# VectorE follows the list of units, logits' units included, in the attention stage of a routed-experts kernel

## The diff under test

VectorE's main loop goes over places of the list. In turn u it takes the maximum of unit u + 1, the mask of unit u (with `sums_inv` as before at tile 4) and in pair 15 the inverse sum of unit u - 2, each only if that unit is a step. `max_tile`, `mask_tile`, `sums_inv` and `last_sum_inv` themselves, the other engines and all waits are as they were. `behind(g)` is the place of step g plus one.

```diff
--- before.py
+++ after.py
@@ -619,16 +619,18 @@
             dve.wait_ge(s_et, 1)
             V.tensor_copy(emb_t[:].rearrange("p k e -> p (k e)"), o_ps[1][:, 0:KC * EXPERTS]).then_inc(s_emb_t, 1)
             max_tile(0, 0)
-            for g in range(STEPS):
-                if g + 1 < STEPS:
-                    max_tile(UNIT_OF[STEP, g + 1], g + 1)
-                mask_tile(UNIT_OF[STEP, g], g)
-                if g >= TILES and g % TILES == 4:
-                    sums_inv(g // TILES - 1)
-                if g - 2 >= LAST:
-                    last_sum_inv(g - 2)
-            last_sum_inv(STEPS - 2)
-            last_sum_inv(STEPS - 1)
+            for u in range(behind(STEPS - 1) + 2):
+                what, g = UNITS[u + 1]
+                if what == STEP:
+                    max_tile(u + 1, g)
+                what, g = UNITS[u]
+                if what == STEP:
+                    mask_tile(u, g)
+                    if g >= TILES and g % TILES == 4:
+                        sums_inv(g // TILES - 1)
+                what, g = UNITS[u - 2]
+                if u >= 2 and what == STEP and g >= LAST:
+                    last_sum_inv(g)
             dve.wait_ge(s_o_sb, UNIT_OF[LOGITS, HEADS_4_5] + 1)
             V.tensor_tensor(part[:, 0, :, :], part[:, 0, :, :], part[:, 1, :, :], ALU.add).then_inc(s_part, 1)
             dve.wait_ge(s_part, 1)
```

## The program it belongs to

```python
scores = scale * np.matmul(q, k.transpose(0, 1, 3, 2))
thresh = np.max(scores, axis=-1, keepdims=True) - tau
scores = np.where(scores >= thresh, scores, -1000000000.0)
attn = np.exp(scores - np.max(scores, axis=-1, keepdims=True))
attn = attn / (np.sum(attn, axis=-1, keepdims=True) + 1e-09)
x = np.matmul(attn, v)                   # all heads side by side: (2304, 512)
logits = xn @ en.T / tau_moe             # rows of x and of expert_emb, scaled to length 1
expert_idx = np.argmax(logits, axis=1)
```

## The kernel as it stood

| | us |
|---|---|
| median of 3 runs (1233.66 to 1237.53) | 1236.66 |
| profiled execution, its own time | 1248.58 |
| its span | 1246.7 |
| TensorE busy | 1152.2 (92%) |
| TensorE weight loads | 1055.1 (85%) |
| VectorE busy | 551.9 (44%) |
| ScalarE busy | 508.5 (41%) |
| GpSimd busy | 245.1 (20%) |
| mean granted TensorE clock | 0.953 of full |

### Its profile

The page is one execution under the profiler, slowest core; times in us unless marked ns, Lnnn a source line. Parts: engine busy times, 40 slices in busy tenths (PEclk is TensorE's granted clock), DMA queues, the critical chain, the costliest instruction groups (busy, mean ns, idle before and its releaser), DMA issues. The chain is left out here.

```text
span 1246.7 us, 19312 instructions
## 1 busy us (share of the span) xinstructions
PE 1152.2 (92%) x6837; PEld 1055.1 (85%) x6838; DVE 551.9 (44%) x910; ACT 508.5 (41%) x900; POOL 245.1 (20%) x185
## 2 busy tenths in 40 slices
PE   5999999877879788999999993999999999999997
PEld 5999999877779776788888873899999999999996
DVE  6777777544544344645454242422232222323221
ACT  5676877556554344444444242212121121212211
POOL 2434354421321002111111111303003030010000
PEclk9999999899995769999999996999999999999999
DMA  4222232601101043636543333201001010000000
GB/s 153 94 95 94 95 126 97 226 13 51 52 1 58 1 154 117 228 121 232 188 159 115 127 106 103 79 7 51 1 1 52 1 51 0 5 20 0 26 1 25
DMA packets 35687, 97.36 MB, mean 78 GB/s; under 512 B 2968, under 2 KB 5272, under 8 KB 35616
## 3 DMA queue, kind: packets, MB, share of 16 engines
q1 hardware_dynamic: 28880, 74.88, 17.2%
q0 software_dynamic: 6560, 21.50, 5.1%
q10 hardware_dynamic: 176, 0.02, 0.0%
HBM read 79.61 MB, written 16.78 MB: 77 GB/s over the span
## 5 line engine op out<-in xcount | busy, mean ns | idle before, releaser
L367 PE MATMUL o_ps<-v_in,prob_t 128*128 128x66 f32 (+1 forms) x1440 | 194.4, 286 | 0.0
L367 PEld LDWEIGHTS o_ps<-v_in,prob_t 128*128 128x128 f32 x1440 | 189.4, 208 | 0.7 <-ACT prob_t L423 0.7
L545 DVE TENSOR_REDUCE neg_max<-scores 128x1 f32<-128x576 f32 x144 | 109.1, 758 | 165.1 <-PE scores L330 165.1
L423 ACT ACTIVATE prob_t<-scores 128x640 f32<-128x640 f32 (+3 forms) x164 | 112.9, 689 | 127.1 <-PE scores L340 114.6
L1438 DVE TENSOR_TENSOR act_in<-gp,sig 128x384 f32<-128x384 f32 x72 | 40.2, 558 | 276.6 <-ACT sig L1384 276.6
L1384 ACT ACTIVATE sig<-gp 128x384 f32<-128x384 f32 x72 | 35.3, 491 | 280.9 <-PE vp L1329 280.9
L340 PE MATMUL scores<-ident,prob 128*128 128x128 f32 x720 | 110.0, 286 | 39.1 <-DVE prob L557 39.1
L340 PEld LDWEIGHTS scores<-ident,prob 128*128 128x128 f32 x720 | 88.3, 147 | 45.3 <-DVE prob L557 45.3
L557 DVE SCALAR_TENSOR_TENSOR prob<-scores,thresh,expo 128x576 f32<-128x576 f32 x144 | 116.3, 808 | 2.5 <-ACT expo L416 2.5
L330 PE MATMUL scores<-kt_hi,qt 128*128 128x288 f32 x320 | 108.5, 354 | 6.9 <-DVE kt_lo L617 3.0
L416 ACT ACTIVATE expo<-scores,neg_max 128x576 f32<-128x576 f32 x144 | 107.1, 744 | 3.8 <-DVE neg_max L545 3.8
(11 more groups left out here) (201 smaller groups left out, 2159.6 us busy)
## 6 DMA issues: line engine op xcount, KB each, us to landing
stage<-in_moe_w SPq DMA_DIRECT2D x18, 1024.0 KB, 5.6
stage_more<-in_moe_w SPq DMA_DIRECT2D x14, 1024.0 KB, 7.6
q_raw<-in_q SPq DMA_DIRECT2D x16, 640.0 KB, 5.0
k_raw<-in_k SPq DMA_DIRECT2D x16, 576.0 KB, 3.8
ys<-y_out POOLq DMA_DIRECT2D x21, 256.0 KB, 2.3
v_in<-in_v SPq DMA_DIRECT2D x16, 330.0 KB, 3.0
stage<-in_moe_w_val SPq DMA_DIRECT2D x3, 1024.0 KB, 5.9
x_rows<-x_sb SPq DMA_DIRECT2D x1, 2304.0 KB, 9.1
```

What stands on the lines that cost most here:

```text
L367: last = nc.tensor.matmul(dst, prob_t[:, u % 3, 128 * c:128 * (c + 1)], src, start=(c == 0), stop=(c == KEY_CHUNKS - 1))
L423: nc.scalar.activation(prob_t[:, u % 3, 0:cols], scores[u % 3][:].rearrange("p a c -> p (a c)")[:, 0:cols], ACT.Copy).then_inc(s_pt_sb, 1)
L545: V.tensor_reduce(neg_max[:, t:t + 1], scores[u % 3][:, :, 0:HALF], mybir.AxisListType.XY, ALU.max, negate=True).then_inc(s_max, 1)
```

## Measured

Change in run time: -4.2%.

The changed kernel takes 1186.0 us in the median of 4 runs (1183.7 to 1189.0), against 1237.1 us before (1233.7 to 1242.8): a ratio of 0.958, 95% interval 0.954 to 0.963, 51 us less. The forecast was 1182 us with a range of 1166 to 1208. Its profiled execution took 1188.04 us, with a span of 1186.1 us, against 1248.58 and 1246.7 us.

A forecast was written before the change was run, and what follows sets the result against it. TensorE was taken as the bound everywhere, losing much only in 228:452 to waits for VectorE's mask. Terms 31.0 + 1.7 + 22 = 54.7 us gave 1182 us in the median, range 1166 to 1208 us.

The forecast's parts named there:

- The long waits: Pairs 10 to 15: TensorE's 17 waits of 1.82 us for the mask before transposes go, 31.0 us removed.
- some 7 us of waits for the mask: 14 waits of 0.48 us, two units behind a logits' unit, stay because the order there is unchanged.
- The copy's waits in pair 15: Two TensorE waits for ScalarE's copy, held by late reciprocals of the inverse sums, go: 1.7 us.
- The pair's sums: Addition at tile 4, now ahead of maximum(5) and GpSimd's subtraction, is no longer stretched from 1.60 us; taken as 0.
- The bound of 8 us: If the tile 4 addition stayed stretched: up to 1.60 us ahead of maximum(5) in five pairs.
- The clock: Attention stage, 78 us at 1.2 GHz: work returning to 2.4 GHz saves 22 us, two thirds of the 32.5 us upper end.
- The rule that the prediction names from the Trainium skill: By it the stage's waits do not cause the clock's falls, the clock stays as it is, clock term 0.
- the rival that the rule gives: Clock does not come back, as much time at 1.2 GHz as now: gain 32.7 us, 1204 us; chance 0.20.
- half of the waits back: Half the waits return under another name through late ScalarE exponential or copy: gain about 16, 1221 us; chance 0.04.
- no effect: mask(L-1), of the step ahead of a logits' unit, waits as before for something hidden: 1237 us; chance 0.02.
- a lasting slow clock: TensorE stays at 1.2 GHz through the stage: 61 us slower, 1298 us; chance 0.02.
- the two clock cases: TensorE's clock as before, 1204 us, chance 0.20; or at 2.4 GHz throughout, 1171 us, chance 0.12.

The follow-up runs named there:

- experiment 7: Experiment 1's kernel with the pair's row sums also ahead of the maximum where a logits' unit follows; inverse sums still late: 1195.6 us, ratio 0.964.
- experiment 2: Kernel before with only pair 15's inverse sums moved to the turn two units behind; maxima and masks as before: 1232.8 us, ratio 0.995.
- experiment 6: Experiment 1's kernel with five unread products ahead of the scores that wait at pair 15's logits' units: 1199.1 us, ratio 0.965.
- experiment 1: Kernel before with only the mask put ahead of the next maximum where a logits' unit follows: 1200.3 us, ratio 0.969.
- experiment 8: Changed kernel with the pair's row sums put back behind the next step's maximum: 1186.6 us, ratio 0.960.
- experiment 3: Kernel before with three unread TensorE products in each of the 17 long waits, mask no sooner: 1226.9 us, ratio 0.989.
- experiment 4: Kernel before with seven unread products instead of three in each of the 17 long waits: 1227.7 us, ratio 0.988.
- experiment 5: Kernel before with the mask ahead of the maximum at only 9 of 17 logits' units: 1230.1 us, ratio 0.993.
- the kernel before again: Kernel before, unchanged, profiled for one more execution: 1241.25 us.

## Looking back

### Why the prediction was right

**The long waits: 31.0 us forecast.** Right. None of 1.82 us is left, and where the forecast had some 7 us of waits for the mask there are 7.7: there are 17 short ones, three more than before, since the clock no longer hides any. With the copy's waits the forecast was 32.7 us; idle time fell by 31.5. One detail was off: the mask does not start right behind the one before it but 0.18 us later, with the end of its exponential. It still ends 1.8 us before TensorE's scores do (240.84 against 242.65), the margin that was forecast.

**The copy's waits in pair 15: 1.7 us.** Right as waits, too small as a price. Left out of the change (experiment 7 against the full change) this part costs 9 us, and alone (experiment 2) it gains 6. In a kernel with a fast clock two waits of 1.42 us stand there, not 1.42 and 0.24; that makes 2.8 us, and the idle times of experiment 7 and the changed kernel, 12.9 and 10.0, say about the same. The rest is busy time at the slow clock (13.6 against 3.6 and 7.0 us slow). For the waits as its cause speaks that pair 15 has 0.0 to 0.5 us of slow time in the five profiles with mask and inverse sums both early, and 10.6 to 31.5 us in the seven with the inverse sums late and nothing in their waits. Against it speaks experiment 6, where the waits were filled and pair 15 still had 17.2 us. So that the waits themselves bring it is not shown.

**The pair's sums: 0.** Right, since they did move ahead of GpSimd's subtraction and take 0.16 us. The bound of 8 us for the case that they stay stretched was of the right kind: experiments 1 and 8 had just that, at 0.9 to 1.1 us a pair, 3 us of idle time in experiment 8, and an upper group of runs 9 to 12 us slower than the others. The prediction gave this case no price through the clock.

**The clock: 22 us of at most 32.5.** Between the two profiles it gave 34.5 us of busy time, above the upper end. In the medians, 51.1 - 31.5 leaves some 20 us for it. Both are true: the profiled execution of before had 78 us of slow time, another one 48. The forecast took its price from one execution and by luck took two thirds of it. That the main cause is TensorE's rest in the long waits is shown by experiments 3 and 4: more work in them, the falls of pairs 10 to 14 all but gone, and the time fell by 12 and 15 us. That half of the waits would bring half of it did not hold (experiment 5). The rule that the prediction names from the Trainium skill ("TensorE: Matmul & The Clock Gate", section "Why this matters for your kernels") ties a fall to idle gaps that are longer than any wait here. It does not hold in this case: TensorE's longest wait in the stage was 1.82 us, the clock fell eight times, and once those waits were gone the kernel took 1186 us and not the 1204 of the rival that the rule gives. Nor do the rows show a size of wait that parts falls from no falls: waits of 1.16 us had none behind them in 228:395 of experiment 3, while three waits of 0.9 us did in experiment 6, and one of 0.48 us in the changed kernel.

**The sum.** 54.7 us forecast, 51.1 measured in the medians. For the profiled executions 1193.9 us were forecast and 1188.0 measured. The start of the stage, 5 us later, was in no term; it comes from the clock's first rise and is scatter, so it was luck that it offset 5 of the 12.5 us by which the clock gave more between the profiles than was forecast. The rivals (half of the waits back, no effect, a lasting slow clock) have nothing in the profile; the two clock cases bracket it.

### What to carry to other kernels

An engine that works through its queue in order must issue first what the bounding engine wants first. If an operation that is ready stands behind one whose input the bounding engine has only just issued, each such place costs the whole chain: look at what ended the idle time of the instruction ahead of the late one. The order is a local matter: one more place behind each logits' unit gained 8 us in the same way, the same rule in every turn lost 6 of them. And price a rest of TensorE twice, once as a wait and once through its clock, but take the second price from several executions.

### What the runs showed of the hardware

How late the clock first rises. Busy time of TensorE in 10:30, and one step's values there, in the kernel before:

```profile
10.00:30.00 20.00, 15.26 (x111) 14.31 (x111) 15.13 (x26) 12.82 (x22) 7.30 (x3) 1.00 0.31 115
```

```profile
20.22 1.23 PE L367 MATMUL o_ps<-v_in,prob_t 128*128 128x66 f32 x10
```

in the changed one:

```profile
10.00:30.00 20.00, 15.35 (x68) 14.46 (x68) 11.64 (x20) 8.83 (x14) 5.16 (x2) 1.00 0.31 113
```

```profile
21.67 2.24 PE L367 MATMUL o_ps<-v_in,prob_t 128*128 128x66 f32 x10
```

and in the kernel before again:

```profile
10.00:30.00 20.00, 15.35 (x74) 14.63 (x74) 12.68 (x21) 9.92 (x16) 5.12 (x2) 0.75 0.31 116
```

The first two lines print a clock of 1.00, but for the changed kernel that is no reading. The trace's record of its clock begins at 31.4 us, with the rise to 1.00, and the view takes a time without a record for full speed. The durations show the slow clock: the changed kernel did 68 products where the kernel before did 111, and the values of a step took 2.24 us, as they do at 1.2 GHz, instead of 1.23. In the third profile the record begins at 16.6 us and has 0.50 from 20.0 to 30.2. So TensorE came to its lasting fast clock at 31.4 us in one execution, at 30.2 and at 16.7 us in others, with the same instructions and the same waits up to there. Over all fourteen profiles that time lies between 16.6 and 35.9 us and the start of the stage between 230.0 and 240.0 us. The five in which the clock had risen by 17.3 us have the start at 230.0 to 232.7, the seven in which it rose at 30.2 us or later at 235.4 to 240.0. It is a part of the scatter of every kernel here.

An addition of 128 x 9 numbers on VectorE takes 0.16 us alone and 2.32 us when it begins beside a GpSimd subtraction of 128 x 1152 numbers that has 2.3 us to go (experiment 1); both end within 0.05 us of each other. Beside the same subtraction a mask kept its 0.81 us (241.63 in the kernel before), a maximum its 0.76 us and a threshold of 128 x 1 its 0.21 us (244.89 and 243.48 in the changed kernel).

Unread products of 128 columns by the identity lengthened TensorE's work by 0.22 us each at 2.4 GHz (three by 0.66 us, experiment 3), about half of what the values' rows had let me expect.
